# Clustered attention: two of twelve probability tiles turned by DMA in 16-bit halves instead of on TensorE

**Profile.** The page is one execution under the profiler, slowest core; times in us unless marked ns, Lnnn a source line. Parts: engine busy times, 40 slices in busy tenths (PEclk is TensorE's granted clock), DMA queues, the critical chain, the costliest instruction groups (busy, mean ns, idle before and its releaser), DMA issues.

```text
span 648.4 us, 10699 instructions
## 1 busy us (share of the span) xinstructions
PE 642.1 (99%) x3914; PEld 571.3 (88%) x3914; DVE 346.9 (54%) x562; ACT 291.4 (45%) x527; POOL 189.7 (29%) x115
## 2 busy tenths in 40 slices
PE   8999999999999999999999999999999999999998
PEld 7767767776777769999999999999999999999997
DVE  5778787787888765343032022222398556651142
ACT  5777777776767754434013013112657245510010
POOL 5673315142247353044021022200374510060000
PEclk8999999999999999999999999999999999999999
DMA  6486654756456411013010010100732120000022
GB/s 222 98 206 179 158 120 124 177 112 158 85 146 130 151 51 50 0 54 110 1 32 17 1 32 16 49 1 0 163 115 16 33 82 0 2 1 1 3 95 97
DMA packets 30798, 50.04 MB, mean 77 GB/s; under 512 B 15824, under 2 KB 19920, under 8 KB 30768
## 3 DMA queue, kind: packets, MB, share of 16 engines
q1 hardware_dynamic: 30768, 49.62, 30.0%
HBM read 24.15 MB, written 3.15 MB: 42 GB/s over the span
## 4 chain that ended last, share of the span: by engine, by line
PE 93%; DVE 4%; ACT 2%; issue 1%; DMA 1%; POOL 0%; POOLq 0%; DVEq 0%
PE ps L521 19%; PE ps L519 19%; PE ps L520 19%; PE ps L576 10%; PE ps L594 10%; PE ps L564 6%; PE ps L565 5%; DVE turn L1410 1%; PE ps L602 1%; PE ps L752 1%; PE ps L540 1%; DMA stage<-tok_r_dram 1%; PE ps L555 1%; PE ps L691 1%; ACT tok_r_s L898 0%
## 5 line engine op out<-in xcount | busy, mean ns | idle before, releaser
L933 ACT ACTIVATE prob<-ps,neg_max 128x768 f32<-128x768 f32 x96 | 86.5, 901 | 35.7 <-DVE neg_max L1234 35.6
L1234 DVE TENSOR_REDUCE neg_max<-ps 128x1 f32<-128x768 f32 x96 | 90.5, 949 | 13.8 <-PE ps L565 12.9
L1056 ACT ACTIVATE g_s<-ps 128x384 fp32r<-128x384 f32 x48 | 23.6, 492 | 139.4 <-PE ps L521 139.4
L521 PE MATMUL ps<-u_s,ch_s 128*128 128x384 f32 (+1 forms) x256 | 85.5, 334 | 0.0
L519 PE MATMUL ps<-u_s,ch_s 128*128 128x384 f32 (+1 forms) x256 | 85.5, 334 | 0.0
L520 PE MATMUL ps<-u_s,ch_s 128*128 128x384 f32 (+1 forms) x256 | 85.5, 334 | 0.0
L576 PE MATMUL ps<-ident,prob 128*128 128x128 f32 x576 | 84.0, 275 | 0.2 <-DVE pt L1244 0.2
L576 PEld LDWEIGHTS ps<-ident,prob 128*128 128x128 f32 x576 | 67.9, 141 | 15.7 <-ACT prob L933 6.0
L564 PE MATMUL ps<-ka,qa 128*128 128x384 f32 x192 | 74.4, 388 | 0.0
L595 PE MATMUL ps<-pt,v_s 128*64 128x384 f32 x192 | 68.8, 494 | 0.0
L594 PE MATMUL ps<-pt,v_s 128*64 128x384 f32 x192 | 68.7, 494 | 0.0
(11 more groups left out here) (162 smaller groups left out, 1327.9 us busy)
## 6 DMA issues: line engine op xcount, KB each, us to landing
stage<-ch_dram SPq DMA_DIRECT2D x9, 768.0 KB, 4.7
qa<-pair_s SPq DMA_DIRECT2D x30, 192.0 KB, 3.0
ka<-pair_s SPq DMA_DIRECT2D x30, 192.0 KB, 4.0
raw<-q_dram SPq DMA_DIRECT2D x8, 384.0 KB, 3.1
raw<-k_dram SPq DMA_DIRECT2D x8, 384.0 KB, 4.5
v_s<-v_dram SPq DMA_DIRECT2D x16, 192.0 KB, 2.4
out_dram<-act_u SPq DMA_DIRECT2D x16, 192.0 KB, 1.9
qb<-pair_s SPq DMA_DIRECT2D x15, 192.0 KB, 3.4
```

The costliest lines, as they stand in the source:

```text
L521: return pe.matmul(o, a_hi, b_hi, start=False, stop=stop)
L933: act.activation(prob[:, s % 2, :].rearrange("p (c k) -> p c k", c=2), ps[:, 2 * (s % 2):2 * (s % 2) + 2, 0:HS], ACT.Exp, bias=neg_max[:, ...
L1234: dve.tensor_reduce(neg_max[:, s % 12:s % 12 + 1], ps[:, slot:slot + 2, 0:HS], AX.XY, ALU.max, negate=True).then_inc(s_max, 1)
```

**Starting point.**

- time, median of 3 (range): 650.56 us (649.48 to 650.84)
- profiled execution, its own time: 650.38 us
- its span: 648.4 us
- TensorE busy: 642.1 us (99%)
- TensorE weight load busy: 571.3 us (88%)
- VectorE busy: 346.9 us (54%)
- ScalarE busy: 291.4 us (45%)
- GpSimd busy: 189.7 us (29%)
- DMA queue 1, share of 16 engines: 30.0%
- mean granted TensorE clock: 0.994

**Computes.**

```python
# batch 2, heads 8, seq 768, head_dim 64, 16 clusters
q_assign = argmax(q_n @ c_n.T); k_assign = argmax(k_n @ c_n.T)
scores = where(q_assign == k_assign, scale * q @ k.T, -1e9)
scores = scores - max(scores)
attn = exp(scores) / (sum(exp(scores)) + 1e-09)
x = attn @ v                                   # heads side by side: (2, 768, 512)
u = x + (relu(x.T @ w_tok1) @ w_tok2).T        # token MLP, 768 -> 256 -> 768
x = u + relu(u @ w_ch1) @ w_ch2                # channel MLP, 512 -> 1536 -> 512
theta = x @ w_theta
y = w_tok_r @ (x * cos(theta)) + w_tok_i @ (x * sin(theta))
u = x + y
out = u + relu(u @ w_ch)
```

**Modification.** Tiles 3 and 9 of each pair are no longer turned by TensorE. ScalarE writes their exp to a buffer of its own; GpSimd copies it into two planes of 16-bit halves (high and low), one DMA transpose turns both planes, and GpSimd joins the halves into `pt`. The semaphore counts of the other ten tiles follow. On the DMA queue the two turns of a pair stand after `load_v(p, 1)` and after `oh_in(p + 1, 0)`. GpSimd's work of a pair is put in a new order, with weights moved to other pairs, and its loop and the queue's are written out. VectorE evicts tile 8 with the denominators ahead of `head_sum(p, 0, 1)`, in place of tile 9 after the row maxima. In the last pair the early token tiles come first, with the turned tiles' copies between them.

```diff
+TURNED = (3, 9)
+ON_PE = tuple(s for s in range(12) if s not in TURNED)
...
+        spare = x2_tok.reshape([P, NT * DM])
+        prob_x = spare[:, 0:S]
+        p_halves = spare[:, S:2 * S].bitcast(U16)
+        p_halves_t = spare[:, 2 * S:3 * S].bitcast(U16).rearrange("p (b q) -> p b q", q=P)
...
+            def turn_tile(p, s, first=False):
+                n = turned_tiles(p, s)
+                sp.wait_ge(s_p_halves, n + 1)
+                if not first:
+                    sp.wait_ge(s_pt_x, n)
+                sp.dma_start_transpose(p_halves_t, p_halves).then_inc(s_p_halves_t, 16)
             def pair(p, first=False, last=False):
                 if not first:
                     sp.wait_ge(s_pv, 4 * p)
                     load_v(p, 1)
+                turn_tile(p, 3, first=first)
                 sp.wait_ge(s_score, 12 * p + 6)
                 stack(p + 1, 0)
                 sp.wait_ge(s_pv, 4 * p + 2)
                 load_v(p + 1, 0)
                 oh_in(p + 1, 0)
+                turn_tile(p, 9)
                 if not last:
                     sp.wait_ge(s_sims, p + 3)
                     load_qk(p + 2)
...
+            def split_tile(p, s, first=False):
+                pool.wait_ge(s_exp, 12 * p + s + 1)
+                if not first:
+                    pool.wait_ge(s_p_halves_t, 16 * turned_tiles(p, s))
+                pool.tensor_copy(p_halves.rearrange("p (h n) -> p h n", h=2),
+                                 prob_x.bitcast(U16).rearrange("p (n h) -> p h n", h=2)).then_inc(s_p_halves, 1)
+            def join_tile(p, s, first=False):
+                half, t = s // HT % 2, s % HT
+                pool.wait_ge(s_p_halves_t, 16 * (turned_tiles(p, s) + 1))
+                if not (first and s < NT):
+                    pool.wait_ge(s_pv, 4 * p + s // HT - 1)
+                pool.tensor_copy(pt[:, half, :, t * P:(t + 1) * P].bitcast(U16).rearrange("p k (q h) -> p h k q", h=2),
+                                 p_halves_t.rearrange("p (h k) q -> p h k q", h=2)).then_inc(s_pt_x, 1)
+            def pair(p, first=False, scaled=True, weights=()):
+                if not first:
+                    pool.wait_ge(s_stack[0], 96 * p)
+                pool.wait_ge(s_stack[1], 96 * p + 96)
                 rounded(pair_s[:, 1, 0, :], raw[:, 1, :], [P, S]).then_inc(s_qk_split, 1)
-                pool.wait_ge(s_qk_c, p)
+                pool.wait_ge(s_qk_c, p + 1)
                 rounded(pair_s[:, 0, 0, :], raw[:, 0, :], [P, S]).then_inc(s_qk_split, 1)
-                pool.wait_ge(s_qk_split, 4 * p + 2)
+                split_tile(p, 3, first=first)
+                pool.wait_ge(s_qk_split, 4 * p + 6)
                 for i in range(2):
                     pool.tensor_tensor(pair_s[:, i, 1, :], raw[:, i, :], pair_s[:, i, 0, :],
                                        ALU.subtract).then_inc(s_qk_split, 1)
+                join_tile(p, 3, first=first)
+                for n in weights:
                     split_weights(n)
+                split_tile(p, 9)
+                join_tile(p, 9)
                 if scaled:
                     scale_q(p + 2)
                     centroids_of(p + 2)
...
+            early(0)
+            split_tile(NP - 1, 3)
+            early(1)
+            join_tile(NP - 1, 3)
+            early(2)
+            early(3)
+            split_tile(NP - 1, 9)
+            weights_hi(W_CH1[1])
+            join_tile(NP - 1, 9)
+            weights_lo(pool, W_CH1[1])
             pool.wait_ge(s_x, 2 * NP)
-            split_weights(W_CH1[3])
+            for n in W_CH1[2:4]:
+                split_weights(n)
...
                 next_score(p, 5)
-                transposed(p, 0, 3)
-                transposed(p, 1, 3)
                 weighted_v(p, 0, 0, first_of_all=first)
...
+                next_score(p, 10)
                 transposed(p, 1, 8)
-                next_score(p, 10)
                 transposed(p, 0, 8)
-                transposed(p, 1, 9)
                 next_score(p, 11)
-                if last:
-                    transposed(p, 0, 9)
                 weighted_v(p, 1, 0)
-                if not last:
-                    transposed(p, 0, 9)
...
                 exp(p, 4)
-                evict(p, 3, first)
                 exp(p, 5)
...
                 evict(p, 7, first)
-                evict(p, 8, first)
+                evict(p, 8, first, half=0, of=p)
                 head_sum(p, 0, 1)
                 row_max(p, 10)
                 row_max(p, 11)
-                evict(p, 9, first, half=0, of=p)
                 head_sum(p, 1, 0)
```

More of the change, by code:

```diff
@@ L44, with pe_tiles, turned_tiles, prob_slot @@
 HALF_PI = 1.5707963267948966
+TURNED = (3, 9)
+ON_PE = tuple(s for s in range(12) if s not in TURNED)
+def pe_tiles(p, s):
+    return len(ON_PE) * (p + s // 12) + sum(x < s % 12 for x in ON_PE)
+def turned_tiles(p, s):
+    return len(TURNED) * (p + s // 12) + sum(x < s % 12 for x in TURNED)
+def prob_slot(s):
+    return ON_PE.index(s % 12) % 2
 def clustered_mixer(nc, q, k, v, cent, tok1, tok2, ch1, ch2, theta_w, tok_r, tok_i, ch, out):
@@ L174, in clustered_mixer @@
         s_pt = [sem("s_pt0"), sem("s_pt1")]
+        s_p_halves = sem("s_p_halves")
+        s_p_halves_t = sem("s_p_halves_t")
+        s_pt_x = sem("s_pt_x")
         s_pv = sem("s_pv")
@@ L336, in _ @@
             pair(0, first=True)
+            for p in range(1, NP - 2):
+                pair(p)
             load_weights(W_CH1[0])
             load_weights(W_CH1[1])
-            with sp.Fori(1, NP - 2) as p:
-                pair(p)
             pair(NP - 2, last=True)
@@ L343, in _ @@
             load_v(NP - 1, 1)
+            turn_tile(NP - 1, 3)
+            turn_tile(NP - 1, 9)
             load_weights(W_CH1[2])
@@ L418, in split_first, with weights_hi @@
                                        ALU.subtract).then_inc(s_qk_split, 1)
[L420 to L423, removed]
+            def split_tile(p, s, first=False):
[4 more added lines that the diff above has]
+                                 prob_x.bitcast(U16).rearrange("p (n h) -> p h n", h=2)).then_inc(s_p_halves, 1)
+            def weights_hi(n):
+                hi, _, _, t, w = chunks[n]
+                pool.wait_ge(s_stage[n % 2], 16 * (n // 2 + 1))
+                rounded(hi, stage_ap(n), [P, t, w]).then_inc(w_split[n], 1)
+            def join_tile(p, s, first=False):
[9 more added lines that the diff above has]
+                pool.wait_ge(s_stack[1], 96 * p + 96)
                 rounded(pair_s[:, 1, 0, :], raw[:, 1, :], [P, S]).then_inc(s_qk_split, 1)
-                pool.wait_ge(s_qk_c, p)
+                pool.wait_ge(s_qk_c, p + 1)
                 rounded(pair_s[:, 0, 0, :], raw[:, 0, :], [P, S]).then_inc(s_qk_split, 1)
-                pool.wait_ge(s_qk_split, 4 * p + 2)
+                split_tile(p, 3, first=first)
+                pool.wait_ge(s_qk_split, 4 * p + 6)
                 for i in range(2):
@@ L430, in split_qk @@
                                        ALU.subtract).then_inc(s_qk_split, 1)
-            def pair(p, first=False, scaled=True, last=False, weights=()):
-                if not last:
[L435 to L438, removed]
+                join_tile(p, 3, first=first)
+                for n in weights:
                     split_weights(n)
+                split_tile(p, 9)
+                join_tile(p, 9)
                 if scaled:
@@ L442, in pair @@
                     centroids_of(p + 2)
-                for n in weights[1:2]:
-                    split_weights(n)
             pool.wait_ge(s_k0_lo, 1)
@@ L450, in _, with early @@
             centroids_of(1, first=True)
-            pair(0, first=True, weights=W_TOK2)
-            with pool.Fori(1, NP - 2) as p:
+            pair(0, first=True, weights=W_TOK1)
+            pair(1, weights=W_TOK2)
+            for p in range(2, NP - 2):
                 pair(p)
[L454 to L460, removed]
+            pair(NP - 2, scaled=False, weights=W_CH1[0:1])
+            def early(t):
                 x_tile = x_tok[:, 0:4 * NT, :].rearrange("p (h t) c -> p h t c", h=4)[:, :, t, :]
@@ L465, in _ @@
                 pool.tensor_tensor(lo, x_tile, hi, ALU.subtract).then_inc(s_x_early, 1)
+            pool.wait_ge(s_stack[0], 96 * NP - 96)
+            pool.wait_ge(s_stack[1], 96 * NP)
+            pool.wait_ge(s_sim_pe, NP - 1)
+            pool.wait_ge(s_x, NP)
+            early(0)
[8 more added lines that the diff above has]
+            weights_lo(pool, W_CH1[1])
             pool.wait_ge(s_x, 2 * NP)
-            split_weights(W_CH1[3])
+            for n in W_CH1[2:4]:
+                split_weights(n)
             pool.wait_ge(s_u_pe, 2 * DT * B)
@@ L569, in transposed @@
             def transposed(p, u, s, first_of_all=False):
-                g = 12 * p + s
-                pe.wait_ge(s_exp, g + 1)
+                pe.wait_ge(s_exp, 12 * p + s + 1)
                 if not first_of_all:
-                    pe.wait_ge(s_pt[u], g)
```

(37 more changed lines are left out.)

**Predicted.** The prediction took TensorE to bound the attention stage: eight pairs each save 1.32 us of transposes and lose 0.7 to a stall, 5.0 us in all, giving 645.5 us, range 639.5 to 651.5.

**After the run.** New time over old: 1.0064, so slower.

The changed kernel takes 654.0 us (median of 4 runs, 653.42 to 654.96) against 650.14 us for the kernel before on the same chip: ratio 1.0064, 95% interval 1.0049 to 1.0079. It is 3.9 us slower, where 5.0 us faster was forecast.

The account below looks back on a forecast made before the run.

Parts of the forecast that it names:

- -10.6, +5.6 and nothing: Forecast's terms: 10.6 us of TensorE transposes saved, a 0.7 us stall added in each of eight pairs, nothing for weight splits.
- TensorE sets the pace; all 10.6 us lie on the path: Attention stage: TensorE is always busy, so dropping 16 tiles' transposes at 0.66 us each saves 10.6 us.
- A stall of 0.7 us a pair, because GpSimd's roundings wait for a later transfer and tile 3 comes late: Each pair: kb lands about 2 us later, tile 3 is ready near 173.2 us, TensorE wants it at 172.3.
- the 1.3 that I took off: Each pair: TensorE was to reach its product over tile 3 1.32 us earlier, at 172.3 instead of 173.60 us.
- the 0.62 forecast: Gain forecast for each pair: 1.32 us of transposes saved less a stall of 0.7 us.
- One pair stood for all eight: Attention stage: stall and saving were sized on one pair and multiplied by 8, for 5.0 us gained.
- The tail moves little: End of the kernel: little change in time, since GpSimd had slack there; no size given.
- The strongest case for the other side, turns landing late under load (656 us): DMA turns land late, both weighted sums wait over 2 us a pair, kernel takes 656 us; chance of slower 0.15.

**Why the prediction was wrong.**

The forecast was 645.5 us, 5.0 us faster; the kernel took 654.0 us, 3.9 us slower than the 650.1 of the kernel before.

**Main cause.** The change put GpSimd's weight splits (6.2 us each) ahead of GpSimd's first copy of tile 9 in three of the eight pairs. In the first pair that copy ran 4.2 us later than it does with the splits moved, the DMA turn was issued 2.5 us later, and the loads of the next q and k, which the change queued behind that turn, came late with it. TensorE waited 0.97 us there for the tile and 1.22 us for the centroids, which GpSimd makes after those loads. With nothing but the splits moved out of the way, the kernel took 650.8 us: 3.2 of the 3.9 us. That it isn't faster than the kernel before has a second cause: the transposes had filled time in which TensorE would have waited anyway. With the DMA route left out altogether and zeros in its place, the kernel still took 647.75 us, 2.5 us under the kernel before, and not 10.6. In one sum: -2.5 for the missing transposes, +3.0 for the route with the splits out of its way (650.76 - 647.75), +3.2 for the splits in its way, 3.7 us in all. The forecast had -10.6, +5.6 and nothing.

**"TensorE sets the pace; all 10.6 us lie on the path": wrong, the largest mistake in size.** The profile showed TensorE 29.00 of 29.00 us busy, and I took each transpose as time on the path. Busy isn't the same as last to be ready. After the scores of tile 11, TensorE needs the half-head sum, which ScalarE and VectorE make from its own previous product. In the kernel before tile 9's transposes ran in the meantime and the wait never showed. Without them, and with the order around tile 8 that the change brought, TensorE waits for it in each pair, and a pair falls from 27.97 to 27.57 us where 27.97 - 1.32 = 26.65 was the work. When ScalarE copied the odd half-head first and tile 8's transposes came first (and the tail's collision was out of the way), the kernel without the route fell to 643.56 us and a pair to 27.15. So 6.7 us of the 10.6 could be had, in a better order than that of the change; how the gain divides between the two moves is not shown. With tile 8's transposes alone put first, the changed kernel took 652.74 us, 1.3 less. The last 0.5 us a pair is, by the trace, waiting for exp of tile 12 and for the token output; that was not tested.

**"A stall of 0.7 us a pair, because GpSimd's roundings wait for a later transfer and tile 3 comes late": the transfer was right, the stall was not there.** In an ordinary pair, counted from the cluster products that mark the pairs, the roundings started 2.35 us later (2 forecast) and tile 3 was done after 12.9 us (13.5 forecast). But TensorE, with its product over this tile at 13.9 us before the change, came to it at 13.5 us, only 0.4 us earlier and not the 1.3 that I took off. That term counted tile 9's transposes too, which lie ahead of the mark, and some 0.3 us of tile 3's 0.66 went into other waits (inferred from the times, not tested). So it never waited for tile 3, except in the first pair (1.49 us, in an execution that had started 1.1 us early). The parts were well sized: copies of 1.46 and 1.93 us against my 1.6 and 2.0, the turn 3.7 against 4.3. Tile 3's turn also finds the DMA engines free (their share was 0.00 from 166 to 170 us, its turn was issued at 169.67). Tile 9's stands in front of the loads (their share was 0.75 in the microsecond in which it was issued, and 0.98 in the 3 us before and the 2 us behind). That an ordinary pair gained 0.28 us in this trace, with the sign of the 0.62 forecast, is luck.

With tile 3 alone turned by DMA the kernel took 646.7 us, faster than the kernel before. With tile 9 alone it took 652.96, but that kernel also kept the change's order around tile 8 and its tail, worth about 2.1 us together, so by this estimate tile 9's turn by itself neither gains nor costs much.

**One pair stood for all eight: wrong.** I sized the stall from an ordinary pair and never placed the weight splits, though the diff moved them. By the third mark the changed kernel was 3.6 us behind, more than the others could gain.

**"The tail moves little": wrong by 0.8 us.** The change leaves two splits of w_ch1 for the token stage instead of one. The second ran against VectorE's subtractions, which took 2.60 and 3.53 us instead of 0.68, and TensorE waited. With that split held back until they were done, the kernel took 653.2 us, 0.8 less.

**The strongest case for the other side, turns landing late under load (656 us), wasn't it either,** though 654.0 us lies nearer to it than to the forecast. In the changed kernel's trace no turn took over 4.1 us to land. Where tile 9's were late, they had started late. But the danger was real: in one execution of nearly the same kernel (tile 8's transposes first) a turn issued at the same place landed in 5.5 us, TensorE waited 2.69 us for its tile, and the execution took 656.08 us. With the loads put directly ahead of tile 9's turn, turns took up to 5.7 us and the kernel 656.15.

**What to carry to other kernels.**

Before you credit an engine with the work taken from it, remove the work without what replaces it: a kernel that leaves it out (647.75 us here) shows at once how much was on the path and how much filled a wait. Place every instruction that the diff moves on its in-order engine or queue, in the odd iterations too: what stands behind a new wait inherits it. And treat like pieces apart, in kernels that differ in nothing else: the turn with DMA idle and slack before its reader gained (646.7 us), its twin did not (652.96 us, about 2 us of which came from an order and a tail that it kept).

**What the runs showed of the hardware.**

- A VectorE subtraction with both inputs in SBUF (128x512) took 0.68 us alone and 2.60 or 3.53 us while GpSimd worked on 128x1536 tiles, ending about half a microsecond after GpSimd's instruction; a VectorE addition with one input in PSUM took 0.55 us in the same stretch. GpSimd's second instruction took 3.84 us there and 3.50 us with the split held back. The Trainium skill, page "SBUF — State Buffer", section "SBUF: two separate sides", says that a VectorE operation with two SBUF inputs and a GpSimd operation that reads SBUF lock each other out for the whole instruction; the trace agrees.
- A DMA turn of 128x1536 16-bit elements (393 KB) landed in 3.7 us and took 1.45 us on the queue that issues it; with loads of q and k issued just ahead of it, up to 5.7 and 2.98 us. Sixteen of them raised the DMA queue's share of sixteen engines from 29.2% of 645.7 us to 34.2% of 651.6 us (without and with the route), so each took about (222.8 - 188.5) / 16 = 2.1 us of all sixteen, an estimate.
